# The high part of one weight chunk in four made by a POOL copy in place of a second load

**Trace summary.** The page is one execution under the profiler, slowest core; times in us unless marked ns, Lnnn a source line. Parts: engine busy times, 40 slices in busy tenths (PEclk is TensorE's granted clock), DMA queues, the critical chain, the costliest instruction groups (busy, mean ns, idle before and its releaser), DMA issues.

```text
span 568.1 us, 10092 instructions
## 1 busy us (share of the span) xinstructions
PE 540.6 (95%) x3268; PEld 459.0 (81%) x3268; DVE 262.0 (46%) x855; ACT 216.2 (38%) x505; POOL 258.2 (45%) x167
## 2 busy tenths in 40 slices
PE   8999999978899999999999999999797778999997
PEld 4899999866688888888888888888686678999986
DVE  6777777668311212321211221221114699989700
ACT  4877777751211211211211211221113454654332
POOL 3002033151693759351873786685654435622210
PEclk9999999997999999999999999999899698999999
DMA  9968997938799969859888969897933502311012
GB/s 246 316 182 267 322 303 215 289 91 290 209 360 308 336 231 364 297 219 332 268 293 291 307 236 365 314 347 278 309 106 106 165 29 55 98 53 39 37 75 92
DMA packets 62676, 128.42 MB, mean 226 GB/s; under 512 B 9824, under 2 KB 16224, under 8 KB 62624
## 3 DMA queue, kind: packets, MB, share of 16 engines
q1 hardware_dynamic: 38608, 68.55, 37.3%
q0 software_dynamic: 17392, 46.93, 25.4%
q10 hardware_dynamic: 6624, 12.23, 6.3%
HBM read 104.28 MB, written 23.41 MB: 225 GB/s over the span
## 4 chain that ended last, share of the span: by engine, by line
PE 68%; DMA 14%; POOL 6%; issue 4%; DVE 4%; ACT 2%; SPq 1%; PEldq 1%; POOLq 0%; DVEq 0%; ACTq 0%
PE bank L1231 43%; DMA stage<-in_moe_w 8%; PE bank L1250 6%; PE bank L1270 5%; POOL w_low L620 4%; DMA w_high<-in_moe_w 4%; PE bank L1259 3%; PE bank L1238 2%; PE bank L1411 2%; PE bank L1293 2%; DVE gate_acc L1035 2%; PE bank L1473 1%; DMA dil_logits<-lg_dil 1%; PE bank L1364 1%; PE bank L1282 1%
## 5 line engine op out<-in xcount | busy, mean ns | idle before, releaser
L620 POOL TENSOR_TENSOR w_low<-stage,w_high 128x2048 fp32r<-128x2048 f32 x32 | 146.9, 4604 | 102.1 <-DMA stage<-in_moe_w 55.9
L1078 ACT ACTIVATE probs<-shifted,negmax 96x128 f32<-96x128 f32 x192 | 66.4, 395 | 29.8 <-PE bank L1259 21.1
L1231 PE MATMUL bank<-w_high,x_high 128*128 x176 | 71.3, 405 | 3.4 <-POOL w_low L620 3.1
L979 DVE TENSOR_TENSOR x_low<-bank,x_high 128x512 fp32r<-128x512 f32 x25 | 17.3, 692 | 123.1 <-ACT x_high L1126 123.1
L1231 PE MATMUL bank<-w_high,h_high 128*128 x184 | 73.8, 401 | 0.0
L1231 PE MATMUL bank<-w_high,h_low 128*128 x184 | 72.0, 391 | 0.0
L1231 PE MATMUL bank<-w_low,h_high 128*128 x184 | 71.8, 390 | 0.0
L1231 PE MATMUL bank<-w_high,x_low 128*128 x176 | 69.3, 394 | 0.0
L1231 PE MATMUL bank<-w_low,x_high 128*128 x176 | 69.1, 393 | 0.0
L1126 ACT CAST x_high<-bank 128x512 fp32r<-128x512 f32 x25 | 14.7, 588 | 142.1 <-PE bank L1364 142.1
L1145 ACT CAST h_high<-bank 128x512 fp32r<-128x512 f32 x50 | 26.9, 590 | 103.6 <-PE bank L1411 97.9
(11 more groups left out here) (195 smaller groups left out, 1054.5 us busy)
## 6 DMA issues: line engine op xcount, KB each, us to landing
w_high<-in_moe_w POOLq DMA_DIRECT2D x32, 1024.0 KB, 12.0
stage<-in_moe_w SPq DMA_DIRECT2D x32, 1024.0 KB, 8.9
y_sorted<-y_sb ACTq DMA_DIRECT2D x23, 256.0 KB, 7.0
vwin<-in_v SPq DMA_DIRECT2D x15, 390.0 KB, 5.9
x_sorted<-gathered SPq DMA_DIRECT2D x21, 256.0 KB, 10.3
x_in<-x_sorted ACTq DMA_DIRECT2D x21, 256.0 KB, 5.5
kT<-in_k SPq DMA_DIRECT2D x32, 152.0 KB, 5.0
out<-o_sb SPq DMA_DIRECT2D x18, 256.0 KB, 2.0
```

Of the source, the lines that this page charges most:

```text
L620: g.tensor_tensor(low, stage[:, c % 2, :], high.bitcast(F32), ALU.subtract).then_inc(split_done, 1)
L979: d.tensor_tensor(x_low[:], bank[:, 0, :], x_high[:].bitcast(F32), ALU.subtract).then_inc(xin_split, 1)
L1078: a.activation(probs[:, j % 2, u, :], shifted[:, j % 2, u, :], ACT.Exp, bias=negmax[:, j % 2, u:u + 1], scale=-1.0).then_inc(exp_done, 1)
L1231: ins = mm(dst, l, r, start=first and i == 0, stop=last and i == 2)
```

**Starting point.**

- time, median of 3 runs: 568.04 us (565.61 to 571.05)
- profiled execution, its time and its span: 569.86 us, 568.1 us
- busy: PE, PEld: 540.6 us, 459.0 us
- busy: POOL, DVE, ACT: 258.2 us, 262.0 us, 216.2 us
- DMA: 128.42 MB, mean 226 GB/s
- `w_high` loads (POOL's queue): 32 of 1024 KB, median 12.0 us to landing
- `stage` loads (SP's queue): 32 of 1024 KB, median 8.9 us to landing
- splits on POOL (L620): 32, 146.9 us in all, 4604 ns each
- L620 on the chain that ended last: 4% of the span

**Computes.**

```python
# attention: plain heads and dilated heads, window 32
x = attention(q, k, v).reshape(4, 576, 512)
logits, local = x @ w_gate, sigmoid(x @ w_local)
for each token:                        # one expert of 8 per token
    e = argmax(logits) if s == 0 or local < 0.5 else prev_e
    h = maximum(x[b, s] @ w1[e], 0)    # w1[e]: 512 x 1024 fp32
    y[b, s] = softmax(logits)[e] * (h @ w2[e])   # w2[e]: 1024 x 512 fp32
gate = sigmoid(causal_conv(y, conv_w))
out = (gate * (y @ w_val)) @ w_out
```

**Patch.** From expert 2 on (`CAST_FROM`), `load_high` leaves out chunk 3, and `split` of that chunk does not wait for such a load. It waits for the raw chunk in the staging buffer, copies it with a cast to fp32r into `w_high` on POOL, waits for that copy, and then subtracts as before. This concerns 6 chunks of 1 MB, one for each of the experts 2 to 7; chunks 0 to 2 of every expert and all chunks of experts 0 and 1 are as they were.

```diff
+CAST_FROM = 2
...
+        high_cast = sem("high_cast")
...
+            def cast_here(e, c):
+                return e >= CAST_FROM and c == CHUNKS - 1
+
             def load_high(e, buf, i):
 
                 for c in range(i * CHUNKS // 2, (i + 1) * CHUNKS // 2):
+                    if cast_here(e, c):
+                        continue
                     dst = w_high[:, bass.ds(buf, 1), c * CHUNK:(c + 1) * CHUNK].rearrange("p o n -> p (o n)")
                     po.dma_start(rows_of(dst, (FF, MODEL)[i]), raw_chunk(e, c)).then_inc(high_loaded[c], 16)
 
             def split(e, c, buf):
 
-                po.wait_ge(high_loaded[c], 16 * (e + 1))
+                if not cast_here(e, c):
+                    po.wait_ge(high_loaded[c], 16 * (e + 1))
                 others = int((e, c) >= (WEIGHTS_AFTER, 2))
                 po.wait_ge(raw_loaded[c % 2], 16 * (2 * e + c // 2 + 1 + others))
                 settle(po)
                 at = bass.ds(buf, 1)
                 high = w_high[:, at, c * CHUNK:(c + 1) * CHUNK].rearrange("p o n -> p (o n)")
                 low = w_low[:, at, c * CHUNK:(c + 1) * CHUNK].rearrange("p o n -> p (o n)")
+                if cast_here(e, c):
+                    g.tensor_copy(high, stage[:, c % 2, :]).then_inc(high_cast, 1)
+                    po.wait_ge(high_cast, e - CAST_FROM + 1)
                 g.tensor_tensor(low, stage[:, c % 2, :], high.bitcast(F32), ALU.subtract).then_inc(split_done, 1)
```

**After the run.** Change in run time: -0.62%.

| | before | after |
|---|---|---|
| median of 20 runs | 569.55 us (565.61 to 572.60) | 565.50 us (564.00 to 570.70) |
| ratio after / before, 95% interval | | 0.9938 [0.9919, 0.9957] |
| span of the profiled execution | 568.1 us | 563.7 us |
| POOL busy | 258.2 us | 265.1 us |
| DMA | 128.42 MB | 122.13 MB |

The kernel is 0.62% faster, within the forecast "within 1%" and 0.7 us from the forecast time of 566.2 us. The gain itself, 4.05 us between the medians, is more than twice the forecast one, which was 1.8 us from the 568.04 us of the first three runs. The runs are less scattered too: 19 of the 20 after lie between 564.0 and 567.5 us, while those of before spread over 7 us.

What follows compares the result with a forecast made beforehand. The prediction took PE to bound the expert stage nearly everywhere, with 4.87 us to win. Copy costs of 2.5 + 2 us less 6.3 us of saved transfers made -1.8 us, hence 566.2 us, 8 times in 10 between 562.5 and 571.

Steps and rivals of the forecast that it cites:

- within 1%: Whole kernel: the forecast outcome that its time changes by no more than 1% either way, given a chance of 0.73.
- What the change could win: Expert stage near 400 us: PE's 3.11 us wait for a split plus 1.76 us at lower clock, 4.87 us or 0.9%.
- Expert 4: POOL's chain of splits: the copy for expert 4 delays it in full, 2.5 us, as its raw chunk lands late.
- Experts 5 and 6: Late chain with full DMA engines: 1 MB less each gives 6.3 us together; their copies cost about 1 us each.
- The copy: On POOL: a one-input copy takes half of a 4.6 us split or a little more, estimated at 2.5 us.
- The sum: Chain of transfers and splits: 2.5 + 2 - 6.3 = -1.8 us, so a shorter chain.
- The feared other side: Chain: three copies of 4.6 us all on it, 13.8 - 6.3 = 7.5 us more waiting, giving 575.5 us.

**Why the prediction was right, and where its steps failed.**

**The main cause.** The gain comes from one of the six loads. In the kernel before, the second load of chunk 3 of expert 4 is issued from POOL at about 289 us, ahead of the high parts of the two last-stage weights, although nothing uses it before 329 us. POOL waited 11.21 us for the first of these weights (7.73 us after the change), and behind them stand the staging buffers that it frees, the loads into them, and every split up to chunk 1 of expert 7, for which PE waited. With that one load replaced by a copy and the five others as before, the ratio was 0.9937 [0.9904, 0.9969]; the full change has 0.9938. With all loads kept, no copy made, and that one load only issued after the two weights, it was 0.9933 [0.9904, 0.9963]. So it is the load's place in POOL's queue, and not the saved traffic, that matters.

The Trainium skill, in "DMA: Bandwidth & Descriptors", section "Two DMAs through the same engine are not ordered", says that descriptors of one queue on one DMA engine start in order. The landing times fit that, though no view here shows the order itself: the load of the first last-stage weight took 12.7 us to land with two loads of expert 4 ahead of it, 9.2 us with one, and 10.3 us with the other one moved behind it, so a load behind it still cost it about 1 us.

**What the change could win: right.** The prediction said that all there is to win is PE's wait of 3.11 us near 400 us and 1.76 us lost to a lower clock after it, 4.87 us. Between 282 and 417 us PE gained 4.74 us. The clock part is in the stretches of the kernel before (the number ahead of the DMA share is the granted clock):

```profile
400.00:406.00 6.00, 3.07 (x13) 2.25 (x12) 0.92 (x2) 0.09 (x1) 5.34 (x3) 0.94 0.79 244
406.00:410.00 4.00, 4.00 (x14) 3.07 (x13) 0.00 (x0) 0.00 (x0) 0.00 (x0) 0.66 1.19 396
```

In the kernel before the granted clock is 0.94 of full speed from 400 to 406 us and 0.66 from 406 to 410 us, that is, for a time at the lower of the two levels, 1.2 GHz, after the wait; a matmul takes 0.63 us there where it took 0.39 us before the wait. After the change the clock is 1.00 up to 410 us.

**Expert 4: wrong in sign, and it was the main term.** The prediction said that the copy for expert 4 delays the chain in full, 2.5 us, since its high part had landed long before and nothing came back for it. That looked only at when the removed load was needed, not at what stood behind it in the queue, and it took the copy for a delay where POOL would have waited anyway: with the copies left out of the changed kernel, POOL issued its loads of expert 6 only 0.2 us earlier (55.35 against 55.54 us after the issue of the w2 loads of expert 4). With copies for experts 2 to 4 alone the chain up to the split that PE waits for was 116.56 - 109.69 = 6.9 us shorter, with expert 4 alone 116.56 - 109.35 = 7.2 us, the copy included.

**Experts 5 and 6: too large.** The prediction gave 6.3 us back for 2 MB at 335 GB/s and took 1 us for each of the two copies, 4.3 us net. With copies for experts 5 to 7 alone the chain was 0.9 us shorter in the profiled run, PE still waited 2.3 us, and the ratio was 0.9979 [0.9946, 1.0013], which is no shown gain. Both terms were off, as far as single profiled runs show it. With the load of expert 4 alone replaced by a copy the chain took 109.35 us; with the loads of chunk 3 left out from expert 2 on and no copy at all it took 105.58 us. So the other loads gave back about 3.8 us, and not 6.3 us: bytes over bandwidth, read off stretches in which the DMA engines are busy, was too high a price here. With the copies the chain was 111.03 us, so those for experts 5 and 6 cost 5.45 us, and not 2 us.

**The copy: shorter than estimated, and paid in the other place.** Estimated were 2.5 us, all of it on the chain for expert 4 and 1 us each for experts 5 and 6. A copy measured 1.905 us (median of six, 128x2048). It was the other way round: next to nothing for expert 4, and for experts 5 and 6 more than their whole length, of which the part beyond 3.8 us stays open. The time did not follow (ratio to before 0.9948 [0.9926, 0.9970] with the copies left out, 0.9938 with them), as PE waits for no split in either. The Trainium skill, in "GPSIMD Engine Reference", section "Engine selection", calls POOL about two times slower than VectorE for operations with two inputs and about at line rate for one input. No run here has these operations on VectorE; on POOL the two-input subtraction took 4.61 us, 2.4 times the copy.

**The sum: right in sign, and near in time partly by luck.** Forecast was a chain 1.8 us shorter; it became 5.5 us shorter, by other terms: expert 4 gave 7.2 us where it was to cost 2.5 us, and the other copies, with their loads left out, took 1.7 us of that back (111.03 against 109.35 us) where experts 5 and 6 were to give 4.3 us. The chain was then early enough for PE's whole wait to go, and the cap of 4.87 us held the gain to 4.05 us. That is still more than twice the 1.8 us forecast. The time came within 0.7 us of 566.2 us because the forecast counted from 568.04 us, the median of three runs, and the median of all twenty is 569.55 us. The feared other side, 575.5 us, had copies as long as a split (4.6 us), and they took 1.9 us. A like time, 575.09 us, ratio 1.0129 [1.0082, 1.0177], was measured when the second loads were kept in place (with HBM as their target, and no split waiting for them) and the copies made as well. How much of that is the copies' and how much the writes to HBM was not separated.

**What to carry to other kernels.**

Before a transfer is replaced by work on an engine, look at what is issued behind it on the same queue: a load that is needed last but issued first is paid by its successors, and to move it can give the same gain for nothing (a ratio of 0.9933 here, against 0.9938 for the six copies). A removed load is priced by the first wait behind it in the queue that ends a chain, not by bytes over bandwidth: with its copy counted, 1 MB gave 7.2 us on the chain in one place, and in another 2 MB gave 0.9 us. And a gain that ends in one wait of PE is capped by that wait; read the cap first, for it held where the terms below it did not.

**What was not expected of the hardware.**

- One 1 MB load less in POOL's queue brought the next one 3.5 us earlier to landing (12.7 to 9.2 us); the eight traces fall into 12.7 to 13.2 us with it ahead, 8.8 to 9.2 us without it, and 10.3 us with it behind.
- In the changed kernel a copy of 1.9 us cost the chain on POOL next to nothing in one place (expert 4) and more than its length in another (5.45 us for the two of experts 5 and 6).
- A chain's lead outlived a point where its engine waits for PE: with copies for experts 2 to 4 alone, POOL issued the loads of expert 6 at 344.23 us, as in the kernel before (344.37 us), and yet its next split began 4.6 us earlier, since its load had landed during the wait.
- The cast copy on POOL took 1.9 us where the subtraction of the same 128x2048 took 4.6 us.
